# Routing between two expert layers: choosing all blocks but the newest in advance, and placing token numbers apart from gates

## The edit

- VectorE chooses the experts of all blocks as soon as the logits of all but the newest are there; the newest block's logits go to a buffer of their own and are chosen with operations on that one block (`pick_newest`).
- The arithmetic of the gates moves behind the expansion of the lanes, and on VectorE behind the copy of the token numbers. Both halves of the gate are expanded by VectorE, no longer by GpSimd.
- Token numbers and gates are placed by separate runs of 31 matmuls, in separate banks: numbers first, gates behind them. GpSimd's first gather waits for the numbers alone.
- The first gathers of the second layer take their indices from `tok_idx` directly, without a copy.
- The tables for weights and blocks are worked out behind the gates' expansion; the casts of the second layer's weights still come after all of route, now after the gates' placement.
- The filler matmuls become 6 and 2 around the last block's transposes, 4 behind its logits, 30 after the counts (34 before), 12 after the numbers, and 6 after the gates (4 before).

```diff
-WARM_START, WARM_FIRST, WARM_COUNT, WARM_GATHER = 12, (12, 6, 0, 0), 34, 4
+WARM_START, WARM_FIRST = 12, (12, 6, 0, 0)
+WARM_Y, WARM_YT, WARM_LOGITS, WARM_COUNT, WARM_SLOTS, WARM_GATHER = 6, 2, 4, 30, 12, 6
...
-        r_set = in_routing("r_set", [P, NB, 3, NBE], F32R)
+        r_tok = in_routing("r_tok", [P, NB, NBE], F32R)
+        r_gts = in_routing("r_gts", [P, NB, 2, NBE], F32R)
...
@@ TensorE, route
-                keep_clock(WARM_COUNT)
+                keep_clock(WARM_COUNT, STILL2_BANK)
                 for t in range(tiles):
                     if t % GB == 0:
                         pe.wait_ge(ones_ready, t // GB + 1)
-                    if t % (2 * GB) == 0:
-                        pe.wait_ge(gts_ready, t // (2 * GB) + 1)
-                    mm = pe.matmul(ps[:, SLOT_BANK, 0:3 * NBE], r_one[:, t], r_set[:, t].rearrange("p s n -> p (s n)"),
+                    mm = pe.matmul(ps[:, SLOT_BANK, 0:NBE], r_one[:, t], r_tok[:, t],
                                    start=(t == 0), stop=(t == tiles - 1))
                 mm.then_inc(slots_placed, 1)
-                keep_clock(WARM_GATHER)
+                keep_clock(WARM_SLOTS, STILL2_BANK)
+                pe.wait_ge(gts_ready, 1)
+                for t in range(tiles):
+                    mm = pe.matmul(ps[:, GATE_BANK, 0:2 * NBE], r_one[:, t], r_gts[:, t].rearrange("p s n -> p (s n)"),
+                                   start=(t == 0), stop=(t == tiles - 1))
+                mm.then_inc(slots_placed, 1)
+                keep_clock(WARM_GATHER, STILL2_BANK)
...
@@ TensorE, end of the first mixture
                 if m == 0:
+                    keep_clock(WARM_Y, STILL2_BANK)
                     turn_y(last)
+                    keep_clock(WARM_YT, STILL2_BANK)
                     route_y(last)
+                    keep_clock(WARM_LOGITS, STILL2_BANK)
...
@@ ScalarE
                     nc.scalar.activation(x_hi[:], ps[:, X_BANK], ACT.Copy).then_inc(xhi_ready[m], 1)
+                    if m == 1 and isinstance(j, int) and j == 0:
+                        act.wait_ge(slots_placed, 2)
                     nc.scalar.activation(x_full[:], ps[:, X_BANK], ACT.Copy).then_inc(xfull_ready[m], 1)
...
-                            keep_logits(j)
+                            keep_logits(j, lg_last[:])
...
@@ GpSimd (its place_gates, which multiplied r_blk with both halves of the gate, is gone)
-                    pool.sem_inc(pool_turn, 1)
-                    nc.gpsimd.tensor_copy(gather_idx[:], meta[:, at(j), 0] if m == 0 else tok_idx[:, at(j)])\
-                        .then_inc(idx_ready[m], 1)
-                    pool.wait_ge(idx_ready[m], j + 1)
+                    known = m == 1 and isinstance(j, int)
+                    if known:
+                        pool.sem_inc(idx_ready[m], 1)
+                    else:
+                        pool.sem_inc(pool_turn, 1)
+                        nc.gpsimd.tensor_copy(gather_idx[:], meta[:, at(j), 0] if m == 0 else tok_idx[:, at(j)])\
+                            .then_inc(idx_ready[m], 1)
+                        pool.wait_ge(idx_ready[m], j + 1)
...
@@ VectorE, route
-                dve.wait_ge(xlo_ready[0], before + 2)
-                dve.wait_ge(lg2_ready, before)
-
+                dve.wait_ge(lg2_ready, newest)
                 link(v.tensor_reduce(mx, logits, AXX, ALU.max))
...
+                def pick_newest():
+
+                    col = bass.ds(newest, 1)
+                    top, number = l_one[:, 0:1], l_one[:, 1:2]
+                    link(v.tensor_reduce(top, lg_last[:, 0:E], AXX, ALU.max),
+                         v.tensor_copy(lg[:, col].rearrange("p a n -> p (a n)"), lg_last[:]))
+                    link(v.tensor_scalar(l_cand[:], lg_last[:, 0:E], top, -2.0 * E, ALU.is_equal, ALU.mult),
+                         v.tensor_copy(r_max[:, col], top))
+                    link(v.tensor_tensor(l_cand[:], l_cand[:], fix("expert"), ALU.add))
+                    link(v.tensor_reduce(number, l_cand[:], AXX, ALU.min))
+                    link(v.tensor_tensor(number, number, r_s[:, 8, col], ALU.add))
+                    v.tensor_scalar(oh_te[:, col].rearrange("p a e -> p (a e)"), l_cand[:], number, None, ALU.is_equal)\
+                     .then_inc(onehot_ready, 1)
+
+                dve.wait_ge(lg2_ready, before)
+                pick_newest()
...
                 full = [P, T, NBE]
-                v.tensor_tensor(r_blk[:, 0:T], blk.unsqueeze(2).broadcast_to(full),
-                                fix("block").unsqueeze(1).broadcast_to(full), ALU.is_equal).then_inc(blk_ready, 1)
-                v.tensor_copy(t_tot[0:1, 1:2], r_ce[0:1, E:E + 1])
-                v.tensor_scalar(t_end[0:1, 1:2], r_ce[0:1, E:E + 1], -1.0, None, ALU.add).then_inc(blocks_known, 1)
-                dve.wait_ge(blk_ready, 1)
-
-                tok = tokens
-                v.tensor_tensor(r_set[:, 0:T, 0], r_blk[:, 0:T], tok.unsqueeze(2).broadcast_to(full), ALU.mult)
+                link(v.tensor_tensor(r_blk[:, 0:T], blk.unsqueeze(2).broadcast_to(full),
+                                     fix("block").unsqueeze(1).broadcast_to(full), ALU.is_equal))
+
+                dve.wait_ge(xlo_ready[0], before + 2)
+                link(v.tensor_tensor(r_tok[:, 0:T], r_blk[:, 0:T], tokens.unsqueeze(2).broadcast_to(full), ALU.mult))
                 for a in range(0, T, GB):
                     b = min(a + GB, T)
                     v.tensor_tensor(r_one[:, a:b], lane[:, a:b].unsqueeze(2).broadcast_to([P, b - a, P]),
                                     fix("lane").unsqueeze(1).broadcast_to([P, b - a, P]), ALU.is_equal)\
                      .then_inc(ones_ready, 1)
+
+                v.tensor_copy(t_tot[0:1, 1:2], r_ce[0:1, E:E + 1])
+                v.tensor_scalar(t_end[0:1, 1:2], r_ce[0:1, E:E + 1], -1.0, None, ALU.add).then_inc(blocks_known, 1)
+                dve.wait_ge(exps_done, 1)
+                dve.wait_ge(out_exp, 1)
+                link(v.tensor_reduce(gate, r_ex[:, 0:T], AXX, ALU.add), v.tensor_scalar(o, o, 1.0, None, ALU.add))
+                dve.wait_ge(slots_placed, 1)
+                v.tensor_scalar(tok_idx[:, 0:NB], ps[:, SLOT_BANK, 0:NB], float(AWAY), None, ALU.add)\
+                 .then_inc(slots_ready, 1)
+                link(v.tensor_scalar(gate, gate, 1e-9, None, ALU.add), v.reciprocal(o, o))
+                link(v.reciprocal(gate, gate))
+                link(v.tensor_tensor(gate, gate, o, ALU.mult))
+                link(v.tensor_tensor(gate, gate, valid, ALU.mult))
+                link(v.tensor_copy(r_gate[:, 0, 0:T], gate))
+                link(v.tensor_tensor(r_gate[:, 1, 0:T], gate, r_gate[:, 0, 0:T].bitcast(F32), ALU.subtract))
+                for i in range(2):
+                    ins = v.tensor_tensor(r_gts[:, 0:T, i], r_blk[:, 0:T],
+                                          r_gate[:, i, 0:T].bitcast(F32).unsqueeze(2).broadcast_to(full), ALU.mult)
+                ins.then_inc(gts_ready, 1)
...
-                dve.wait_ge(slots_placed, 1)
-                v.tensor_scalar(tok_idx[:, 0:NB], ps[:, SLOT_BANK, 0:NB], float(AWAY), None, ALU.add)\
-                 .then_inc(slots_ready, 1)
-                link(v.tensor_copy(slot_val[:].rearrange("p s n -> p (s n)"), ps[:, SLOT_BANK, 0:3 * NBE]))
-                v.tensor_tensor(gate_of[:, 1], slot_val[:, 1, 0:NB], slot_val[:, 2, 0:NB], ALU.add).then_inc(gates_ready, 1)
+                dve.wait_ge(slots_placed, 2)
+                link(v.tensor_copy(slot_val[:].rearrange("p s n -> p (s n)"), ps[:, GATE_BANK, 0:2 * NBE]))
+                v.tensor_tensor(gate_of[:, 1], slot_val[:, 0, 0:NB], slot_val[:, 1, 0:NB], ALU.add).then_inc(gates_ready, 1)
```

More of the change, by code:

```diff
@@ L110, in program @@
         f_by = flat[:, NB * E:3 * NB * E].rearrange("p (s t e) -> p s t e", e=E, t=NB)
-        slot_val = sb("slot_val", [P, 3, NBE], F32)
+        slot_val = sb("slot_val", [P, 2, NBE], F32)
+        lg_last = sb("lg_last", [P, 2 * E], F32)
+        l_cand = sb("l_cand", [P, E], F32)
+        l_one = sb("l_one", [P, 2], F32)
         gate_of = sb("gate_of", [P, 2, NB], F32)
@@ L189, in program @@
         h_lo = in_block("h_lo", [P, FF], F32R)
+        x_hi = in_block("x_hi", [P, DM], F32R)
         x_full = in_block("x_full", [P, DM])
-        x_hi = in_block("x_hi", [P, DM], F32R)
         x_lo = in_block("x_lo", [P, DM], F32R)
@@ L224, in program @@
         A_BANK, COUNT_BANK, Y_BANK, S_BANK, X_ROWS_BANK, LG_BANK = 0, 2, 3, 4, 5, 6
-        PRE_BANK, TOT_BANK, SLOT_BANK = 0, 1, 2
+        PRE_BANK, TOT_BANK, SLOT_BANK, GATE_BANK = 0, 1, 2, 5
         H_BANK, HT_BANK, X_BANK, O_BANK, YT_BANK, LG2_BANK = 0, 2, 4, 5, 6, 7
-        STILL_BANK = 7
+        STILL_BANK, STILL2_BANK = 7, 3
         consts_in = sem("consts_in")
@@ L390, in _, with keep_clock @@
         def _(pe):
-            def keep_clock(n):
+            def keep_clock(n, bank=STILL_BANK):
                 for _ in range(n):
```

(48 more changed lines are left out.)

## What the kernel has to compute

```python
def _moe2_ref(x, w_gate, w_output_gate, w1, w2):
    logits = x @ w_gate
    e_idx = np.argmax(logits, axis=1)
    logits_s = logits - logits.max(-1, keepdims=True)
    probs = np.exp(logits_s)
    probs /= probs.sum(-1, keepdims=True) + 1e-09
    gate_w = probs[np.arange(N), e_idx]
    eom = 1.0 / (1.0 + np.exp(-(x @ w_output_gate)))
    out = np.zeros((N, D), dtype=np.float32)
    for e in range(E):
        mask = e_idx == e
        if not mask.any():
            continue
        h = np.maximum(x[mask] @ w1[e], 0.0)
        ye = h @ w2[e]
        out[mask] = gate_w[mask, None] * eom[mask, e, None] * ye
    return out

def reference(**kwargs):
    attn_out = _attn_ref(**attn_kwargs)
    x = attn_out.transpose(0, 2, 1, 3).reshape(B * S, H * D)
    x = _moe_ref(x=x, **moe_kwargs)
    return _moe2_ref(x=x, **moe2_kwargs)
```

## The kernel as it stood

| | |
|---|---|
| median of 3 runs (lowest to highest) | 925.54 us (924.8 to 927.0) |
| the profiled execution: time, and span of its trace | 926.98 us, 925.2 us |
| busy: PE / PEld / DVE / ACT / POOL | 94% / 78% / 36% / 34% / 51% |
| granted PE clock, mean of the execution | 0.967 |

### Its profile

The page is one execution under the profiler, slowest core; times in us unless marked ns, Lnnn a source line. Parts: engine busy times, 40 slices in busy tenths (PEclk is TensorE's granted clock), DMA queues, the critical chain, the costliest instruction groups (busy, mean ns, idle before and its releaser), DMA issues. The chain is left out here.

```text
span 925.2 us, 18662 instructions
## 1 busy us (share of the span) xinstructions
PE 867.6 (94%) x5214; PEld 721.8 (78%) x5218; DVE 332.2 (36%) x542; ACT 314.6 (34%) x558; POOL 472.2 (51%) x464
## 2 busy tenths in 40 slices
PE   7999978799999999999998768999999999999993
PEld 4899966688888888888887446888888888888872
DVE  4888877700000240000014781253400484343400
ACT  1222243243343343343344003334333433433430
POOL 4455554544444555444446353566555566656542
PEclk9999989899999999999999769999999999999996
DMA  7888772621011142101014133144311364433100
GB/s 283 305 240 271 225 240 56 243 98 46 34 34 37 53 159 75 34 34 46 31 33 141 52 100 122 58 165 162 131 45 38 118 199 129 136 117 115 55 11 22
DMA packets 34443, 103.96 MB, mean 112 GB/s; under 512 B 10362, under 2 KB 10522, under 8 KB 31856
## 3 DMA queue, kind: packets, MB, share of 16 engines
q1 hardware_dynamic: 17120, 71.47, 24.5%
q0 software_dynamic: 10096, 25.71, 8.0%
q10 hardware_dynamic: 7200, 6.41, 2.0%
HBM read 87.39 MB, written 20.89 MB: 117 GB/s over the span
## 5 line engine op out<-in xcount | busy, mean ns | idle before, releaser
L576 PE MATMUL ps<-w_all,h_hi 128*128 (+1 forms) x864 | 278.9, 404 | 8.5 <-POOL h_lo L926 6.2
L1360 DVE CAST w_all<-stage 128x1024 f32 (+1 forms) x80 | 73.6, 920 | 479.5 <-PE ps L552 404.6
L552 PE MATMUL ps<-w_all,x_hi 128*128 (+1 forms) x864 | 243.1, 403 | 1.8 <-ACT x_hi L730 0.9
L576 PEld LDWEIGHTS ps<-w_all,h_hi 128*128 128x128 f32 x864 | 161.1, 192 | 44.0 <-issue 7.4
L552 PEld LDWEIGHTS ps<-w_all,x_hi 128*128 128x128 f32 x864 | 159.9, 190 | 36.6 <-issue 2.8
L576 PE MATMUL ps<-w_all,h_lo 128*128 (+1 forms) x432 | 172.2, 399 | 0.0
L919 POOL TENSOR_TENSOR x_lo<-x_full,x_hi 128x512 fp32r<-128x512 f32 x57 | 78.1, 1370 | 156.3 <-ACT x_full L731 156.3
L926 POOL TENSOR_TENSOR h_lo<-h_full,h_hi 128x512 fp32r<-128x512 f32 x108 | 139.1, 1311 | 27.0 <-ACT h_hi L743 26.2
L552 PE MATMUL ps<-w_all,x_lo 128*128 (+1 forms) x432 | 136.0, 395 | 0.8 <-POOL x_lo L919 0.6
L1362 DVE TENSOR_TENSOR w_all<-stage,w_all 128x1024 f32 (+1 forms) x80 | 121.4, 1517 | 10.9 <-DVE w_all L1360 0.5
L735 ACT ACTIVATE h_sb<-ps 128x1024 f32<-128x1024 f32 x54 | 55.3, 1025 | 171.8 <-PE ps L552 171.8
(11 more groups left out here) (213 smaller groups left out, 874.5 us busy)
## 6 DMA issues: line engine op xcount, KB each, us to landing
stage<-weights SPq DMA_DIRECT2D x88, 512.0 KB, 3.9
qkv_sb<-qkv SPq DMA_DIRECT2D x20, 1024.0 KB, 7.6
x_rows<-x_sb ACTq DMA_DIRECT2D x24, 256.0 KB, 5.7
qkv_sb<-qkv SPq DMA_DIRECT2D x4, 768.0 KB, 5.2
decay_sb<-decay SPq DMA_DIRECT2D x1, 774.0 KB, 10.1
xg<-y_rows,gather_idx POOLq DMA_INDIRECT x31, 3.5
xg<-x_rows,gather_idx POOLq DMA_INDIRECT x29, 3.3
out<-y_sb,scatter_idx POOLq DMA_INDIRECT x28, 2.8
```

The costliest lines, as they stand in the source:

```text
L552: mm = pe.matmul(ps[:, H_BANK + n], x[:, k * P:(k + 1) * P], w[:, cols_at(off, k * FF + n * 512)], start=(k == 0 and first), stop=(k == KD ...
L576: mm = pe.matmul(ps[:, O_BANK], h[:, f * P:(f + 1) * P], w[:, cols_at(off, KD * FF + f * DM)], start=(f == 0 and first), stop=(f == KF - 1 ...
L1360: v.tensor_copy(w_hi[:, cols], raw).then_inc(whi_ready, 1)
```

## A guess before measuring

TensorE waits at the handover for a chain mostly on VectorE. About 4 us less on the gather is mostly given back; 1.8 us from the second gather and about 1 from the clock give some 2.6: 923.0 us, 919.8 to 927.6.

## Timing with the edit

New time over old: 0.9955, so close to no change.

The changed kernel takes 920.05 us (median of 20 runs, 917.09 to 924.66) against 924.73 us for the kernel before, measured beside it (20 runs, 922.14 to 928.73). The ratio, estimated from all of these runs, is 0.9955, with a 95% interval of 0.9939 to 0.9970, which is 4.2 us less (2.8 to 5.6; the two medians alone differ by 4.7 us).

What follows compares the result with a forecast made beforehand.

Steps and rivals of the forecast that it cites:

- the shorter wait for the second gather: At the second block's turn, TensorE's 2.94 us wait shrinks, as the second gather lands about 1.8 us sooner.
- a better clock: Over the handover, mostly at half speed before, the clock drops less, worth about another microsecond.
- the expansions keep their length: On VectorE ahead of the first gather, the four expansions of 7.79 us stay.
- placing the numbers takes 1 us behind them: Behind the expansions, only seven narrow matmuls are left on TensorE, about 1 us in place of 2.6.
- the weight casts lengthen the first product: Second layer's casts start near 548 in place of 543.10, so the first product ends about a microsecond later.
- The sum on the first gather: Up to the second layer's first gather, about 4 us less, reduced by some 0.6 for filler matmuls.
- up to the one-hot of the chosen experts: Choosing 30 of 31 blocks leaves the chain, small one-block operations replace it: 0.9 us less up to the one-hot.
- the fillers' delay: Filler matmuls ahead of the last transposes take back some 0.6 us of the gain on the first gather.
- the steps behind it: Steps behind the one-hot, no longer with gate work between them, take 0.7 us less.
- the copy ahead of the gather and the wait behind it: Ahead of the first gather, the index copy goes, with the 0.8 us behind it.
- Most of it is given back at once: Most of the gain on the first gather is lost, as gates and tables now come before the weight casts.
- The case that the prediction named as slower: TensorE places gates at half clock: 31 matmuls take 7.0 us, casts start at 551, kernel 928.5 us; slower's chance 0.20.

## Afterwards

### Why the prediction was right, and where its account was not

It forecast 2.6 us less, and 4.2 us less were measured (ratio 0.9955, 0.9939 to 0.9970). The direction was right and the size too small. The measured 920.05 us lies inside the range of 919.8 to 927.6 by 0.25 us; the forecast was counted from 925.54 us, and the kernel before took 0.8 us less when it was measured again, so that much of the miss is not the forecast's. What carried it, the shorter wait for the second gather and a better clock, was right in kind. Three of its steps were wrong: that the expansions keep their length, that placing the numbers takes 1 us behind them, and that the weight casts lengthen the first product.

**The main cause.** The first four gathers of the second layer no longer copy their indices, so the second block's rows are there when TensorE has finished the first block's first product. Before the change TensorE stood still for 2.94 us there. With this part alone added to the kernel before, the ratio was 0.9968, 3.0 us less; with the copies put back into the changed kernel, TensorE waited 3.20 us again, its clock was at half speed for the 10 us behind, and the ratio was 1.0000. The prediction named this wait and put its gain at 1.8 us. The gather is issued 2.1 us sooner, and it also took 4.1 us from issue to landing in place of 6.7, so its rows land 4.7 us sooner and the whole wait is gone. TensorE turns them 4.2 us sooner: 2.9 us of wait, and 1.2 us by which the work ahead of it ended sooner.

**The sum on the first gather was nearly right, by errors that cancel.** It was put at about 4 us, less 0.6 for fillers. Counted from the last work ahead of the change, the gather is issued 4.1 us sooner. The prediction had said that the four expansions of the lanes on VectorE "stay"; they went from 7.79 to 4.50 us. They had run beside four multiplications on GpSimd, and with GpSimd again at work beside them they took 6.83 us. The Trainium skill, in "SBUF — State Buffer", section "Who interferes with whom", says that a VectorE instruction with two inputs in SBUF contends with a GpSimd instruction that reads SBUF; the expansions are of that kind, and the runs agree. In the other direction, the prediction allowed 1 us from the last expansion to the placed numbers, in place of 2.6; it took 3.6 us. All 31 matmuls ran at half clock, at 0.22 us each, behind 2.5 us in which TensorE had been idle. With twelve more fillers ahead of them they took 4.95 us, and with the fillers of the kernel before 4.49 us at full clock, ending 1.3 us behind the last expansion: the step failed by the clock. Two terms fit: 0.3 us up to the one-hot of the chosen experts, the fillers' delay included (0.9 less 0.6 were estimated), and 1.0 us in the steps behind it (0.7 were estimated). The last was too large: the copy ahead of the gather and the wait behind it were to give 1.0 us and gave 0.6, since the changed kernel still waits 0.86 us between the token numbers and the issue.

**"Most of it is given back at once" was right, by another cause.** The prediction blamed VectorE's casts of the weights, which now start behind the gates: the first product was to end a microsecond later. They do start 4.3 us later, and that product ended 1.2 us sooner. The casts do not bear on the first block: its product began at 543.11, before the first of these chunks was ready at 544.11, and went on to the second quarter of its weights at 545.85, when the second chunk was ready only at 547.15. Its weights had been split ahead of the routing, and the casts are for the next expert (so says the order of the kernel's code, and these times agree). What held the start of the second layer was TensorE's own queue. The rows of the first gather land 3.4 us after its issue, at 537.0 us of that trace, and TensorE turns them at 541.57, behind 12 fillers, the 31 matmuls of the gates and 6 more fillers. So the first turn did not move (32.70 us against 32.48). With the changed kernel's first gather held until the gates were expanded, the ratio was 0.9966 (0.9946 to 0.9986), not to be told from the changed kernel's: the gather could start 1.5 us later with no wait at the first turn. What a gather would cost that waits until the gates are placed too, as before the change, no run shows.

**The clock was right in kind.** The prediction allowed about a microsecond for less work at half clock. From its first matmul to the copy of its result the first product took 7.2 us in place of 8.0, and no half clock lies behind it, where before one did at the second turn. With the fillers of the kernel before, the gates took 6.83 us in place of 3.65, the first product 8.4 us, and the ratio was 0.9983: the fillers are worth about 2.6 us, with intervals that just touch. The case that the prediction named as slower (928.5 us), gates placed at half clock, is just this one; it cost 2.6 us and left the kernel faster than before. The casts, by which it was to be slower, do not hold up the first product.

**The parts do not add up.** Copies back costs 4.2 us, GpSimd busy beside the expansions 4.6 us (1.0005 against 0.9955), old fillers 2.6 us, and each is measured against one gain of 4.2 us. In the traces each of them brings back one or both of the same two things, TensorE idle before a turn and work at half clock. Beyond the direct indices alone 1.2 us are left (0.9955 against 0.9968), and those two intervals overlap; how they divide between expansions and clock stays open; choosing the experts of 30 blocks in advance was not tried by itself. In the trace the step from the last logits to the one-hot went from 3.06 to 1.80 us, and the logits themselves, with fillers ahead of them, came 1.0 us later.

### What to carry to other kernels

When a handover is made shorter, follow the engine that has to start behind it: here the first gather came 4.1 us sooner and its rows lay waiting behind work that had been moved into TensorE's queue, and the gain came from the second gather. An index copy on the queue that issues gathers costs more than its own length where TensorE then falls idle and loses its clock: leaving such copies out, of which the one that mattered took 1.18 us, was worth 3.0 us here. Work that is moved from GpSimd to VectorE can shorten VectorE's part, if both had worked on SBUF side by side.

### What the runs showed of the hardware

- VectorE's expansions, 128 x 1,024 each, took 1.22 us (median) with GpSimd quiet, 2.04 us in the kernel before and 1.98 us with GpSimd made busy beside them. Side by side the two engines behaved as if they took turns, and the one that started first kept its length. In the kernel before, VectorE's multiplication started at 529.85 us and took 1.18 us, and GpSimd's, started 0.04 us later, took 2.04; with GpSimd made busy, its own started 0.05 us ahead and took 1.04 us, and VectorE's took 2.05. Behind that, as long as both were at work, every one of these instructions on either engine took 1.9 to 2.1 us, a little less than the two lengths alone (1.04 and 1.22 us) come to.
- The copy of 128 indices took GpSimd 0.18 us as a rule and 1.18 us while VectorE was splitting weights. An indirect gather occupies it for 1.03 to 1.06 us as a rule; beside that work it took up to 2.04 us. The first gather's rows, with the queues idle, came 3.3 to 3.5 us after the issue; the second gather's, beside the weight loads, 4.1 to 6.7 us.
- Behind a wait of 2.94 us (kernel before) and of 3.20 us (copies put back) TensorE turned the rows at half clock, in 1.11 and 1.12 us; behind a wait of 1.76 us (first gather held back) it did so in 0.66 us, with a granted clock of 1.00 in the 5 us around it and the 5 us behind.
- The same code met the half clock at different places. Up to the placing of the numbers, the changed kernel and the one with the first gather held back are alike; the 31 matmuls took 6.80 us in one execution and 4.23 in the other. With twelve more fillers ahead of them, the stretches of low clock were 530 to 535 us (0.50) and 540 to 550 us (0.66, 0.68), where the changed kernel had them from 525 to 535 us (0.57, 0.50). The Trainium skill, in "TensorE: Matmul & The Clock Gate", section "Part 1: The HAM clock gate", says that the number of slow matmuls differs from run to run for one kernel, and these traces agree.
